# The last product of attention: pairs of heads issued alternately from the upper and the lower 64 partitions

### What is the reference?

```python
def _attn_ref(q, k, v, p):
    scale = 1.0 / np.sqrt(q.shape[-1])
    def sm_attn(qq, kk, vv):
        s = scale * np.matmul(qq, kk.transpose(0, 1, 3, 2))
        s = s - np.max(s, axis=-1, keepdims=True)
        a = np.exp(s)
        a = a / (np.sum(a, axis=-1, keepdims=True) + 1e-09)
        return np.matmul(a, vv)
    p_packed = sm_attn(p, k, v)
    return sm_attn(q, p_packed, p_packed)      # the last product is this one's a @ p_packed
...
x = rows of attn_out by token, 512 features
x = _moe_ref(x)     # RMS norm, silu(x @ w_gate) * (x @ w_val), @ w_out   (512 -> 1536 -> 512)
x = _moe2_ref(x)    # h = x @ w_in, h * cos(h), @ w_out                   (512 -> 2048 -> 512)
```

### What was edited?

A piece no longer takes one pair of heads and both halves of the tokens. It takes one half of the tokens and both pairs of a group, one from the lower and one from the upper 64 partitions, one in each bank of the ring. Both banks are entered before the first matmul. The six matmuls are issued in turn: high by high for the lower rows, then for the upper rows, then high by low for both, then low by high for both. The number of pieces and their places in the program stay, and so do the count and the sizes of matmuls, copies and semaphore increments. `keep_outputs` writes result i to where it now belongs in `xt`. Every stage outside these two functions is as it was.

```diff
-            def token_outputs(b, c):
-                if c == 0:
+            def token_outputs(b, k):
+                if k == 0:
                     pe.wait_ge(pp_lo, b + 1)
                     wait_read(pe, b, A2_USE + 1)
                     wait_read(pe, b, A2_USE + 2)
-                g, rows = c // 2, slice(c % 2 * 2 * NP, (c % 2 + 1) * 2 * NP)
-                for half in range(2):
-                    cols = slice(half * HALF, (half + 1) * HALF)
-                    bank = enter_ring(b, X_USE + 2 * c + half)
-                    product(bank[:, 0:HALF], pphi[rows, g, :], pplo[rows, g, :], a2hi[rows, g, cols],
-                            a2lo[rows, g, cols], True, True).then_inc(ring_filled, 1)
+                g, cols = k // 2, slice(k % 2 * HALF, (k % 2 + 1) * HALF)
+                banks = [enter_ring(b, X_USE + 2 * k + i) for i in range(2)]
+                for w, m, first, last in ((pphi, a2hi, True, False), (pphi, a2lo, False, False), (pplo, a2hi, False, True)):
+                    for i in range(2):
+                        rows = slice(i * 2 * NP, (i + 1) * 2 * NP)
+                        mm = pe.matmul(banks[i][:, 0:HALF], w[rows, g, :], m[rows, g, cols], start=first, stop=last)
+                        if last:
+                            mm.then_inc(ring_filled, 1)
...
-                half = slice((i % 2) * HALF, (i % 2 + 1) * HALF)
-                nc.scalar.activation(xt[:, i // 2, half], bank[:, 0:HALF], ACT.Copy
+                half = slice(i // 2 % 2 * HALF, (i // 2 % 2 + 1) * HALF)
+                nc.scalar.activation(xt[:, 2 * (i // 4) + i % 2, half], bank[:, 0:HALF], ACT.Copy
                                      ).then_inc(ring_free[(X_USE + i) % 2], 1)
```

### Where does the old version spend its time?

One profiled execution on the slowest core, in us unless ns is written; L12 is line 12 of the kernel. 1 busy time (PEld: TensorE's weight loads), 2 busy tenths in 40 slices (PEclk: granted clock), 3 DMA queues, 4 the chain that ended last, 5 costly groups with the idle time before them and its releaser, 6 DMA issues.

```text
span 1856.4 us, 25532 instructions
## 1 busy us (share of the span) xinstructions
PE 1831.5 (99%) x9306; PEld 1494.8 (81%) x9306; DVE 1012.2 (55%) x1556; ACT 668.5 (36%) x1081; POOL 482.0 (26%) x399
## 2 busy tenths in 40 slices
PE   8799999999999999999999999999999999999999
PEld 6677777777888888888888878888888888888887
DVE  3754564555454233322222376767767676767675
ACT  2345545544432221211111134343434343434343
POOL 3501111101344343311111632222222222222222
PEclk9999999999999999999999999999999999999999
DMA  6533324330322322211111310010101010101000
GB/s 222 167 128 148 147 73 150 121 122 23 127 98 79 125 97 96 85 68 62 46 50 59 122 57 23 24 46 0 45 0 45 0 45 0 45 0 45 0 23 23
DMA packets 40869, 131.81 MB, mean 71 GB/s; under 512 B 3696, under 2 KB 4720, under 8 KB 32880
## 3 DMA queue, kind: packets, MB, share of 16 engines
q1 hardware_dynamic: 40816, 131.09, 19.5%
HBM read 83.89 MB, written 47.19 MB: 71 GB/s over the span
## 4 chain that ended last, share of the span: by engine, by line
PE 96%; DVE 3%; ACT 1%; issue 0%; POOL 0%; DVEq 0%; ACTq 0%
PE ps L442 31%; PE ps L444 30%; PE ps L443 30%; PE ps L503 1%; PE ps L460 1%; PE ps L636 1%; PE ps L489 1%; PE ps L475 0%; PE ps L545 0%; PE ps L522 0%; ACT xt L745 0%; DVE xraw L1036 0%; DVE xlo L1041 0%; DVE tmp L1016 0%; DVE angle L1175 0%
## 5 line engine op out<-in xcount | busy, mean ns | idle before, releaser
L424 POOL TENSOR_TENSOR glo<-gate,ghi 128x512 fp32r<-128x512 f32 x144 | 191.7, 1331 | 588.5 <-ACT ghi L914 588.5
L395 POOL TENSOR_TENSOR hlo<-prod,hhi 128x512 fp32r<-128x512 f32 x108 | 147.0, 1361 | 700.7 <-ACT hhi L774 700.7
L1046 DVE TENSOR_TENSOR sig<-sig,ps 128x512 f32<-128x512 f32 x108 | 74.2, 687 | 370.9 <-ACT sig L769 370.9
L914 ACT ACTIVATE ghi<-gate 128x512 fp32r<-128x512 f32 x144 | 91.1, 632 | 405.2 <-DVE gate L1184 405.2
L442 PE MATMUL ps<-wout,ghi 128*128 128x512 f32 x576 | 224.8, 390 | 2.6 <-POOL glo L424 2.6
L442 PE MATMUL ps<-xhi,win 128*128 128x512 f32 x576 | 225.2, 391 | 0.0
L444 PE MATMUL ps<-xhi,win 128*128 128x512 f32 x576 | 224.4, 390 | 0.0
L443 PE MATMUL ps<-xlo,win 128*128 128x512 f32 x576 | 224.4, 390 | 0.0
L443 PE MATMUL ps<-wout,ghi 128*128 128x512 f32 x576 | 224.4, 390 | 0.0
L444 PE MATMUL ps<-wout,glo 128*128 128x512 f32 x576 | 224.4, 390 | 0.0
L1167 DVE TENSOR_SCALAR turns<-ps 128x512 f32<-128x512 f32 x144 | 99.4, 690 | 169.5 <-PE ps L444 168.4
(11 more groups left out here) (111 smaller groups left out, 3173.8 us busy)
## 6 DMA issues: line engine op xcount, KB each, us to landing
xraw<-x_scratch SPq DMA_DIRECT2D x17, 1024.0 KB, 5.3
k_sb<-k_t SPq DMA_DIRECT2D x16, 576.0 KB, 5.2
q_sb<-q_t SPq DMA_DIRECT2D x8, 1152.0 KB, 5.1
x_scratch<-xt SPq DMA_DIRECT2D x8, 1152.0 KB, 4.3
xn_scratch<-xraw SPq DMA_DIRECT2D x9, 1024.0 KB, 3.8
part_scratch<-tmp SPq DMA_DIRECT2D x9, 1024.0 KB, 5.1
xraw<-xn_scratch SPq DMA_DIRECT2D x9, 1024.0 KB, 6.8
tmp<-part_scratch SPq DMA_DIRECT2D x9, 1024.0 KB, 4.8
```

Of the source, the lines that this page charges most:

```text
L395: nc.gpsimd.tensor_tensor(hlo[f % RING1][:], prod[f % 2][:], hhi[f % RING1][:].bitcast(F32), ALU.subtract).then_inc(h_lo, 1)
L424: nc.gpsimd.tensor_tensor(glo[f % RING2][:], gate2[f % 2][:], ghi[f % RING2][:].bitcast(F32), ALU.subtract).then_inc(g_lo, 1)
L914: nc.scalar.activation(ghi[e % RING2][:], gate2[e % 2][:], ACT.Copy).then_inc(g_hi, 1)
L1046: nc.vector.tensor_tensor(sig[f % 2][:], sig[f % 2][:], ps[:, GATE_BANK, :], ALU.mult).then_inc(gv_free, 1)
```

### How long did it take before?

| | before |
|---|---|
| median of 3 runs | 1854.01 us (1852.22 to 1857.13) |
| profiled execution, span | 1856.4 us |
| TensorE busy | 1831.5 us, 99% |
| VectorE, ScalarE, GpSimd busy | 1012.2, 668.5, 482.0 us |
| the last product's matmuls | 192 of 9306 |

### Faster or slower?

About level: a run takes 0.14% less time than it did.

| | before | changed |
|---|---|---|
| median | 1855.12 us (20 runs, 1852.17 to 1857.75) | 1852.40 us (20 runs, 1849.79 to 1855.04) |
| profiled execution, span | 1856.4 us | 1851.4 us |
| TensorE busy | 1831.5 us | 1820.4 us |

The ratio is 0.9986, with a 95% interval of 0.9979 to 0.9992: 2.7 us less, where 3.3 were forecast, and inside what was called no change (0.3%). The 1852.4 us lie in the range.

What follows compares the result with a forecast made beforehand. TensorE, busy for 99% of the span, was taken as the bound. Batches 2 to 7 gain 4.7 us, batch 0 loses 1.2 and batch 1 0.2: 3.3 less than 1854.0, so 1850.7 us, range 1847.5 to 1860.

Steps and rivals of the forecast that it cites:

- Overlap of different rows: In every piece, alternating matmuls on lower and upper 64 rows run at once: three steps where there were six.
- rival 1: In all pieces, matmuls do not overlap and six steps of 0.133 us stay: +8.4 us, 1862.4; chance 0.10.
- rival 2: In all pieces, matmuls overlap but weight loads queue, a pair taking 0.22 us: +4.4 us, 1858.4; chance 0.07.
- rival 4: In all pieces, every change of rows exposes its weight load, steps of 0.24 us: +20 us, 1874; chance 0.03.
- Single pieces: Two per batch in batches 2 to 7: each falls from 0.99 to 0.60 us, 4.7 us gained in all.
- Double pieces: In batches 2 to 7, waiting for the second copy (0.405 us) takes the 0.39 saved: 2.17 against 2.16, no gain.
- Batches 2 to 7 together: Six batches with two single pieces each gain 4.7 us; their double pieces gain 0.
- Batch 0: Four pieces before the norm: copies end later, two pieces at half clock; 1.2 us lost, bounds 0.5 and 1.3.
- The lower bound of 0.5: In batch 0 at full clock, the last copy ends 6.22 us after the start, not 5.73: 0.5 us lost.
- Batch 1: Two double pieces: the first gives -0.1 us, the second delays `packed_scores` by 0.3; together 0.2 us lost.
- Rival 5: Batch 0 costs only 0.5 us and batch 1's half clock stays away: -5.7 us, 1848.3; chance 0.07.
- Rival 3: Longer idle time in double pieces brings half clock, 1.7 us per stretch; all six: +6.9 us, 1860.9; chance 0.07.

Runs made afterwards that it cites:

- e2: Changed kernel with pieces as before (six matmuls on the same 64 rows), both banks entered first and matmuls alternating between banks; 1863.98 us, ratio 1.0048 to before.
- e1: Changed kernel with the six matmuls of a piece not alternated: three on the lower rows, then three on the upper; 1851.14 us, ratio 0.9984 to before.
- e5: Kernel before with only the rows and columns of a piece regrouped as in the change, each bank entered before its own three matmuls; 1847.57 us, ratio 0.9963.
- e4: Changed kernel with the double pieces of batches 2 to 7 parted, the third piece six matmuls after the second; 1847.24 us, ratio 0.9959 to before.
- e3: Changed kernel with the old pieces kept in batches 0 and 1, so only batches 2 to 7 are changed; 1849.83 us, ratio 0.9973 to before.
- e9: Changed kernel with the old pieces kept in batches 2 to 7, so only batches 0 and 1 are changed; 1856.72 us, ratio 1.0007 to before.
- e7: Changed kernel with matmuls that nobody reads filling TensorE's gaps in batches 0 and 1; 1851.63 us, ratio 0.9979 to before.
- e6: e5 with the double pieces of batches 2 to 7 parted as in e4; 1845.66 us, ratio 0.9947 to before.
- e8: e6 with matmuls that nobody reads filling TensorE's gaps in batches 0 and 1; 1845.69 us, ratio 0.9949 to before.

### Why was the prediction right?

**Overlap of different rows: right, and for a reason taken too narrowly.** The value chosen, three steps of about 0.13 in a piece, is what the timeline shows, and the single piece came out at 0.59 for 0.60. Rivals 1, 2 and 4 are excluded by it; e2 shows what rival 1 would have looked like. But the part of the change to which the gain was ascribed, the alternation, does nothing: e1 and e5 have the same overlap without it.

The Trainium skill ("TensorE: Matmul & The Clock Gate", Part 3: Packing small matmuls) says that matmuls in different row groups run at once, and the trace agrees (two in 0.40 us where one takes 0.40). The same section says that matmuls start and end strictly in program order. Under that rule e1 would have overlapped once in a piece and taken 0.86 us for it, by an estimate from the steps of the earlier trace rows (0.99 less one step of 0.13); it took 0.60. Here page and measurement differ, and the measurement decides: within 64 rows the order held, across them it did not.

**Single pieces: right.** 12 x 0.40 = 4.8 us against 4.7 forecast.

**Double pieces: right mechanism, term off by a tenth.** The wait for the second copy eats the gain (e4 takes the wait away and gets it). The copy was counted at 0.405 us, the step between two copies in the earlier trace rows. There the second copy had waited for its matmuls; two ready ones take 0.71, which already stood in the earlier trace rows as 0.69. Four of the six double pieces gained 0.11 us each for that, two 0.01: 0.5 us in all, not 0.

**Batches 2 to 7 together:** 5.2 us by the traces, 5.0 by e3, 4.7 forecast.

**Batch 0: right direction, the size in part by luck.** Forecast 1.2 us lost, with two pieces at half clock. In the changed kernel's trace no piece of batch 0 ran at half clock. It began within batch 0 before (41.25 in the earlier trace rows) and only behind it after, so that from the first matmul to the square it was 43.59 - 37.77 = 5.82 against 42.98 - 36.92 = 6.06, 0.24 more; and the square, looked for about a microsecond after 43.59, came at 42.98. The lower bound of 0.5 compared these unlike cases: 5.73 had a piece at half clock in it, 6.22 had none. It came out at 0.24, since a restart took 1.53 and not 1.57 and the last two copies 0.71 and not 0.81. Like with like, both at full clock, the loss is 0.98 (e3 against changed). The case on which the 1.2 was reckoned came about in e9, where the clock fell before the third piece (granted clock 0.50 from 38.5 to 42.0):

```profile
35.33 0.40 PE L549 MATMUL ps<-a2hi,pphi 64*128 64x288 f32 x2
...
38.41 0.61 PE L549 MATMUL ps<-a2hi,pphi 64*128 64x288 f32 x2 [0.85 <-ACT xt L760]
...
42.25 1.91 ACT L772 ACTIVATE tmp<-xt 128x2048 f32<-128x2048 f32 x1
```

There it is 6.92 us from the first matmul to the square, 1.10 more than before. Where the clock falls moves from one execution to the next, and the prediction had treated it as fixed. That a delay here is paid in full at the end no trace shows, as said at e3; e9's ratio is in keeping with it and no more.

**Batch 1: small as forecast.** The first double piece takes 2.86 us where it took 2.87, and `packed_scores` came 3.08 us after the start of the second and not 2.82: 0.25 lost, forecast 0.2; e1, e4 and e9 show the same. One stretch at half clock more than before (97.7 to 100.9) cost this execution some 1.7 us. The forecast had it only inside its range. That the change brings this stretch is not shown: e1, e4 and e9, with the same pieces in batch 1, have one stretch there, as before and e3 do. Rival 5, without a stretch in batch 1, did not come about either.

**The sum.** 5.0 gained (e3), 1.3 lost (e9, not by itself clear of zero). The steps read like with like from the traces give 5.2 - 0.98 - 0.25 = 4.0 gained, against 3.3 forecast and 2.7 measured, whose interval goes from 1.5 to 3.9. So the terms together gave 0.7 us too little gain: 0.5 of it from the double pieces, 0.2 from batch 0, 0.1 from the single pieces, and batch 1 slightly the other way. That the timed 2.7 lies nearer to 3.3 than these 4.0 do says nothing for the forecast: its interval holds the one and ends just short of the other.

The profiled executions differ by 5.0 because the losses of batches 0 and 1 are made up for in them: batch 2's first piece starts at 140.42 us before and at 140.49 after, and from there on the gain of batches 2 to 7 is whole. The changed kernel's execution had come to batch 0's pieces 0.85 us earlier (36.92 against 37.77), in code that the change does not touch. The changed kernel's was timed at 1853.49 us with a span of 1851.4, so 2.1 lie around the span, and it stands 1.1 above its median. By the same 2.1 that of before would have been timed at about 1858.5 (an estimate), 3.4 above the median of 20 runs and above all of them. The difference, 2.3, is what parts 5.0 from 2.7.

**Rival 3** did not come about in batches 2 to 7, where 0.95 us beyond the usual step passes between two starts in the changed kernel (1.08 - 0.13). In e2 it did twice, with 0.83. Nor did it in the traces of e1, e3, e5 and e7, which keep the double pieces. Why e2, with shorter idle time but longer double pieces, drew it and they did not is left open. The prediction's statement that five such stretches would make the kernel slower by 0.3% is a little off by its own terms: 5 x 1.7 - 3.3 = 5.2 us, below its 5.6.

### What carries over to other kernels?

When a product contracts only 64 rows, put its neighbour in the program on the other 64 rows and in another bank; here that alone brought six steps down to three and a piece from 0.99 to 0.60 us, and no order by hand was needed. Whether the other bank is needed was not tried. Do not bind the two halves by waiting for both banks: give each its wait directly before its matmuls (e5: 1.08 us less in batch 0). And place such pieces so that the copies of one are done before the next comes, since a product that takes less time can leave the copying of its result as the limit (e4).

### What did the runs show of the hardware?

- TensorE started a matmul that stood three places back in the program, on the other 64 rows, 0.01 us after the first and 0.23 us before the second (e1). A waiting one on the upper rows did not hold back the three of the lower rows that stood before it, nor they it: 0.30 us apart in e5, by their own banks.
- Two matmuls on the same 64 rows in different banks follow each other by 0.13 us (e2), on different rows two start within 0.01 us and both end in the time of one (0.40 and 0.41 us).
- Two copies of 128 x 288 from PSUM take 0.71 us on ScalarE if both are ready, one 0.41.
- With the waits for both banks before the same matmul, TensorE restarts at 1.55 in batches 2 and 7 and at 1.46 in batches 3 to 6, which run in the program's loop. With one wait per matmul, as in e5, all six restart at 1.16. How the two forms differ was not followed further.
- Stretches of half clock stood in batch 1 in most traces, and their number changed between executions of the same code: two in the changed kernel and one in e1, e4 and e9, none in e5 and two in e6, none with the fillers of e7 and e8. Each lasted 3.4 us, in which about half as many matmuls start, so that it takes some 1.7 us.
